# Layer one of a fused attention and two-layer MLP: the last gate moved across a step's border, the keys' maximum moved to the step's end, first operands made two chunks sooner, one transposed piece turned later

### What is the reference?

```python
q_s = softmax(q, over the head dimension)      # exp(q - max) / (sum + 1e-9)
k_s = softmax(k, over the sequence)            # exp(k - max) / (sum + 1e-9)
kv = np.einsum('bhsd,bhse->bhde', k_s, v)
x = np.einsum('bhsd,bhde->bhse', q_s, kv)      # then to 2304 x 512

h = x @ w_in                                   # layer one
r = np.maximum(h, 0.0)
x = (s * (r * r) + b) @ w_out

h = x @ w_in2                                  # layer two
sp = np.log1p(np.exp(h))                       # h itself above 20
out = (h * np.tanh(sp)) @ w_out2
```

### Which lines change?

On ScalarE, C21's affine step and high part of a layer-one step, and the late unit's exp, stand behind the next step's P1 copy (`finish_layer_one`), and the next block's high parts behind W_high. In step 0 C21's ReLU stands ahead of C22's gate. On VectorE C21's low part and the late unit's shift open the next step, and the late unit's maximum closes its own. The operands of block 0 are made from chunk 27 on, where it was 29, and three attention units (`EXTRA`) come two or three chunks sooner. On TensorE the late kv product, x product and the transposes of `turn` stand some products later in a step.

```diff
--- before.py
+++ after.py
@@ -222,10 +222,11 @@
             return a[:, f // GF, :, f % GF * P:(f % GF + 1) * P]
 
         START = {1: (1, 0), 4: (1, 1), 7: (1, 2), 10: (1, 3), 13: (2, 0), 16: (2, 1), 19: (2, 2), 22: (2, 3)}
-        EXTRA = {17: (4, 0), 20: (3, 0), 23: (4, 1), 24: (4, 2), 26: (4, 3), 27: (5, 0)}
+        EXTRA = {14: (4, 0), 17: (3, 0), 20: (4, 1), 23: (4, 2), 24: (4, 3), 25: (5, 0)}
         WIDE = (3, 5)
         Q_ORDER = [(0, p) for p in range(NP)] + [at for _, at in sorted((START | EXTRA).items())]
-        X_UNITS = ([(pos, p) for pos in range(3) for p in range(NP)] + [(3, 0)] + [(4, p) for p in range(NP)] + [(5, 0)])
+        X_UNITS = ([(pos, p) for pos in range(3) for p in range(NP)][:-1] + [(3, 0), (2, NP - 1)] +
+                   [(4, p) for p in range(NP)] + [(5, 0)])
         KV_OF = {0: 0, 1: 1, 2: 2, 4: 3}
 
         class Unit:
@@ -384,9 +385,9 @@
         USUAL_X = ({1: ("T1", "T3"), 2: ("T2", "T4")},
                    {2: ("B11", "T1"), 3: ("T2", "B22"), 4: ("T3", "B21"), 5: ("T4",)},
                    {3: ("B11", "T1"), 4: ("T2", "B22"), 5: ("T3", "B21"), 6: ("T4",)})
-        LATE_X = ({5: ("T1", "T3"), 6: ("T2", "T4")},
+        LATE_X = ({5: ("T1", "T3", "T2", "T4")},
                   {6: ("B11", "T1", "T2", "B22"), 7: ("T3", "B21", "T4")},
-                  {6: ("B11", "T1"), 7: ("T2", "B22", "T3", "B21", "T4")})
+                  {6: ("B11", "T1", "T2"), 7: ("B22", "T3", "B21", "T4")})
 
         def x_at(n, stage):
 
@@ -403,9 +404,9 @@
                     engine.wait_ge(z_taken_act, act_count(k - 2))
                     engine.wait_ge(z_taken_dve, dve_count(k - 2))
 
-        FIRST_X_T = {29: ("T1", "T3"), 30: ("T2", "T4")}
-        FIRST_X_HI = {30: ("B11", "T1"), 31: ("T2", "B22")}
-        FIRST_X_LO = {31: ("B11", "T1")}
+        FIRST_X_T = {27: ("T1", "T3"), 28: ("T2", "T4")}
+        FIRST_X_HI = {28: ("B11", "T1"), 29: ("T2", "B22"), 30: ("T3", "B21"), 31: ("T4",)}
+        FIRST_X_LO = {29: ("B11", "T1"), 30: ("T2", "B22"), 31: ("T3", "B21")}
         T_COUNT = {"T1": 1, "T3": 2, "T2": 3, "T4": 4}
 
         def load_q0(engine, n):
@@ -742,7 +743,7 @@
                 pos, f = c // FC, c % FC
                 if unit_at(c - 5):
                     (x_hi if unit_at(c - 5).pos == 1 else take_x)(unit_at(c - 5))
-                if c == 28:
+                if c == 26:
                     take_x(Unit(3, 0))
                 for n in (unit_at(c - 3), extra_at(c - 3)):
                     if n:
@@ -821,57 +822,69 @@
                 act.wait_ge(z_ready, z_count(k) + 1)
                 nc.scalar.activation(qbuf[:], Z[4], ACT.Copy).then_inc(turn_ready, 1)
 
+            def finish_layer_one(n):
+                affine(n, "C21")
+                G_high(n, "C21")
+                if late_unit(n):
+                    k_exp(late_unit(n))
+                if n == NJ:
+                    take_z(0, 4)
+
             for n in range(NSTEP):
                 k, j = divmod(n, NJ)
                 leave = n > 0 and j == 0
+                turning = leave and BLOCKS[k - 1][0] == 0
                 take_p(n, "P1")
-                if n == 0:
-                    for name in ("T3", "B21", "T4"):
-                        X_high(0, name)
+                if n and layer(n - 1) == 0:
+                    finish_layer_one(n - 1)
+                if n - 1 == 2 * NJ:
+                    take_z(1, 4)
                 take_p(n, "P5")
+                if n == NP + 1:
+                    take_x(Unit(5, 0))
                 take_p(n, "P6")
+                if turning:
+                    stage_turn(k - 1)
                 if n + 1 < NSTEP:
                     W_high(n + 1, 0)
                     W_high(n + 1, 1)
-                if leave and BLOCKS[k - 1][0] == 0:
-                    stage_turn(k - 1)
-                elif leave:
+                if layer(n) == 0:
+                    for name in x_at(n, 1):
+                        X_high(k + 1, name)
+                if n == NJ + 1:
+                    act.preload_act_table_set("mish")
+                if leave and not turning:
                     take_z(k - 1, 0)
                 gate(n, "C12")
                 G_high(n, "C12")
                 take_p(n, "P7")
-                if leave and BLOCKS[k - 1][0] == 0:
-                    take_z(k - 1, 0)
                 if leave:
                     take_z(k - 1, 2)
                 O_high(n)
+                if n == 0:
+                    relu21(n)
                 if late_unit(n - 1):
                     take_x(late_unit(n - 1))
-                if n == NP + 1:
-                    take_x(Unit(5, 0))
                 gate(n, "C22")
                 G_high(n, "C22")
+                if turning:
+                    take_z(k - 1, 0)
                 if layer(n):
                     mish(n, "C21")
                     mish(n, "C11")
                     G_high(n, "C21")
                     G_high(n, "C11")
-                else:
-                    relu21(n)
+                    if leave and not turning:
+                        take_z(k - 1, 4)
+                    for name in x_at(n, 1):
+                        X_high(k + 1, name)
+                else:
                     if n == 0:
                         take_y(TILES - 1)
+                    else:
+                        relu21(n)
                     affine(n, "C11")
                     G_high(n, "C11")
-                    affine(n, "C21")
-                    G_high(n, "C21")
-                if late_unit(n):
-                    k_exp(late_unit(n))
-                if leave:
-                    take_z(k - 1, 4)
-                for name in x_at(n, 1):
-                    X_high(k + 1, name)
-                if n == NJ + 1:
-                    act.preload_act_table_set("mish")
             for q in (0, 2, 4):
                 take_z(NB - 1, q)
 
@@ -1085,14 +1098,13 @@
                 if own:
                     q_max(own)
                     q_shift(own)
-                if c == 27:
+                if c == 28:
                     W_lower(0)
                 for name in FIRST_X_T.get(c, ()):
                     X_sum(0, name)
                 for name in FIRST_X_LO.get(c, ()):
                     X_lower(0, name)
-            for name in ("T2", "B22", "T3", "B21", "T4"):
-                X_lower(0, name)
+            X_lower(0, "T4")
 
             def sum12(n):
                 dve.wait_ge(bank_b_done, 3 * n + 2)
@@ -1130,25 +1142,27 @@
                 k, j = divmod(n, NJ)
                 leave = n > 0 and j == 0
                 first = layer(n) == 0
+                if n and layer(n - 1) == 0:
+                    G_lower(n - 1, "C21")
                 if late_unit(n - 1):
-                    kv_norm(late_unit(n - 1))
+                    k_shift(late_unit(n - 1))
                 sum12(n)
                 if first:
                     square_of(n, "C12")
+                if late_unit(n - 1):
+                    kv_norm(late_unit(n - 1))
                 if n + 1 < NSTEP:
                     W_lower(n + 1)
                 if leave:
                     take_z(k - 1, 1)
                 G_lower(n, "C12")
-                if late_unit(n):
-                    k_max(late_unit(n))
                 sum22(n)
                 if first:
                     square_of(n, "C22")
+                O_lower(n)
                 if n == 0:
                     for i in (1, 3):
                         take_y(TILES - 1, i)
-                O_lower(n)
                 sum11(n)
                 if first:
                     square_of(n, "C11")
@@ -1157,10 +1171,9 @@
                     take_z(k - 1, 3)
                 if first:
                     square_of(n, "C21")
+                    G_lower(n, "C11")
                     if late_unit(n):
-                        k_shift(late_unit(n))
-                    G_lower(n, "C11")
-                    G_lower(n, "C21")
+                        k_max(late_unit(n))
                 else:
                     G_lower(n, "C21")
                     G_lower(n, "C11")
@@ -1194,7 +1207,7 @@
                     pe.wait_ge(v_in0[n.p], 16)
                 else:
                     pe.wait_ge(kexp_done, n.ki - NP + 1)
-                    pe.wait_ge(x_ready, n.xi)
+                    pe.wait_ge(x_ready, n.xi - 1 if (n.pos, n.p) == (2, NP - 1) else n.xi)
                     pe.wait_ge(v_in, 16 * PAIR * (n.ki - NP + 1))
                 for j in range(J):
                     for h in range(PAIR):
@@ -1416,21 +1429,21 @@
             for n in range(1, NSTEP):
                 product(n, "P1")
                 down(n - 1, 0)
-                if late_unit(n - 1):
-                    kv_product(late_unit(n - 1))
+                if n == NP + 1:
+                    x_product(Unit(5, 0))
                 product(n, "P5")
                 product(n, "P6")
                 down(n - 1, 1)
+                if late_unit(n - 1):
+                    kv_product(late_unit(n - 1))
```

(6 more changed lines are left out.)

### Where does the old version spend its time?

One profiled execution on the slowest core, in us unless ns is written; L12 is line 12 of the kernel. 1 busy time (PEld: TensorE's weight loads), 2 busy tenths in 40 slices (PEclk: granted clock), 3 DMA queues, 4 the chain that ended last, 5 costly groups with the idle time before them and its releaser, 6 DMA issues.

```text
span 849.3 us, 11362 instructions
## 1 busy us (share of the span) xinstructions
PE 822.4 (97%) x4382; PEld 712.0 (84%) x4382; DVE 513.8 (61%) x761; ACT 481.7 (57%) x826; POOL 148.2 (17%) x191
## 2 busy tenths in 40 slices
PE   8999999999789999999999999999999999999998
PEld 6788888888677788788888889989989989898897
DVE  6887768756676567776767554553654644534433
ACT  5654334353456567677766665655656645645543
POOL 5100000010221221313122212112112121121110
PEclk9999999999999999999999999999999999999999
DMA  9922521210124213122313122122331131321212
GB/s 258 339 50 60 119 51 41 66 53 0 51 54 128 78 50 100 49 84 67 98 52 99 51 73 77 50 78 71 125 96 54 50 100 63 122 89 50 73 52 75
DMA packets 110166, 69.96 MB, mean 82 GB/s; under 512 B 47136, under 2 KB 96288, under 8 KB 110112
## 3 DMA queue, kind: packets, MB, share of 16 engines
q1 hardware_dynamic: 109152, 68.11, 27.3%
q10 hardware_dynamic: 960, 1.11, 0.5%
HBM read 64.49 MB, written 4.72 MB: 81 GB/s over the span
## 4 chain that ended last, share of the span: by engine, by line
PE 80%; DVE 8%; ACT 5%; issue 3%; DMA 2%; POOL 2%; SPq 0%; ACTq 0%; DVEq 0%; POOLq 0%
PE banks L1305 26%; PE banks L1345 24%; PE banks L1251 10%; PE banks L1269 10%; PE banks L1349 5%; DMA W_raw<-in_moe_w_in_dram 2%; PE banks L1234 2%; DVE hbuf L1117 1%; DVE W L995 1%; DVE O L1000 1%; ACT hbuf L797 1%; PE banks L1202 1%; PE banks L1215 1%; DVE G L1121 1%; ACT X_hi L694 1%
## 5 line engine op out<-in xcount | busy, mean ns | idle before, releaser
L1345 PE MATMUL banks<-O_hi,G 128*128 128x512 f32 x640 | 221.7, 394 | 1.3 <-DVE G L1121 1.0
L1305 PE MATMUL banks<-X_hi,W_hi 128*128 128x384 f32 (+1 forms) x560 | 185.1, 330 | 14.9 <-ACT cbuf L778 5.3
L1305 PE MATMUL banks<-X_hi,W 128*128 128x384 f32 (+1 forms) x560 | 182.2, 325 | 0.0
L1100 DVE TENSOR_TENSOR hbuf<-banks,cbuf 128x384 f32<-128x384 f32 (+1 forms) x40 | 21.2, 531 | 199.3 <-PE banks L1305 199.3
L1345 PEld LDWEIGHTS banks<-O_hi,G 128*128 128x128 f32 x640 | 120.4, 188 | 23.8 <-issue 2.1
L1305 PEld LDWEIGHTS banks<-X_hi,W_hi 128*128 128x128 f32 x560 | 105.4, 188 | 28.1 <-issue 12.8
L1345 PE MATMUL banks<-O,G 128*128 128x512 f32 x320 | 126.4, 395 | 0.0
L598 POOL TENSOR_TENSOR W_raw<-W_raw 128x256 f32<-128x256 f32 x40 | 32.6, 816 | 481.3 <-DMA W_raw<-in_moe_w_in_dram 443.8
L1121 DVE TENSOR_TENSOR G<-hbuf,G 128x384 fp32r<-128x384 f32 (+1 forms) x160 | 82.5, 528 | 38.8 <-ACT G L810 38.6
L1305 PEld LDWEIGHTS banks<-X_hi,W 128*128 128x128 f32 x560 | 105.4, 188 | 0.0
L1305 PE MATMUL banks<-T,W_hi 128*128 128x384 f32 (+1 forms) x320 | 104.1, 325 | 0.0
(11 more groups left out here) (118 smaller groups left out, 1310.2 us busy)
## 6 DMA issues: line engine op xcount, KB each, us to landing
O_raw<-in_moe_w_out_dram SPq DMA_DIRECT2D x40, 512.0 KB, 4.2
W_raw<-in_moe_w_in_dram SPq DMA_DIRECT2D x40, 256.0 KB, 2.7
W_raw<-in_moe_w_in_dram SPq DMA_DIRECT2D x80, 128.0 KB, 2.7
out_dram<-xy SPq DMA_DIRECT2D x18, 256.0 KB, 2.6
kbuf<-in_k_dram SPq DMA_DIRECT2D x24, 144.0 KB, 3.2
g_flat<-in_v_dram SPq DMA_DIRECT2D x24, 144.0 KB, 3.3
win_raw<-in_moe_w_in_dram SPq DMA_DIRECT2D x3, 1024.0 KB, 11.2
wout_raw<-in_moe_w_out_dram SPq DMA_DIRECT2D x3, 1024.0 KB, 12.7
```

Of the source, the lines that this page charges most:

```text
L1305: last = nc.tensor.matmul(bank_a(n) if on_a else bank_b(n), w[:, i, :], x[:, i, :], start=(name in ("P1", "P5", "P2") and i == 0 and m == ...
L1345: last = nc.tensor.matmul(Z[i], g2[:, f, a, cols], w[:, f, :], start=(j == 0 and f == 0 and m == 0), stop=(j == NJ - 1 and f == 1 and m == ...
```

### How fast was the old version?

| | before |
|---|---|
| time, median of 3 runs | 850.22 us (849.72 to 850.4) |
| time of the profiled execution | 851.08 us |
| its span | 849.3 us |
| TensorE (PE) busy | 822.4 us, 97% |
| VectorE (DVE) busy | 513.8 us, 61% |
| ScalarE (ACT) busy | 481.7 us, 57% |
| GpSimd (POOL) busy | 148.2 us, 17% |
| granted TensorE clock, mean | 0.994 |

### What did the forecast say?

TensorE, busy 822 of 849 us, could win only its gaps, about 19 us; the late all-reduce delaying GpSimd's sums was the main term. 850.2 - 14 + 17 = 853 us, 8 times in 10 between 841 and 860 us.

### What happened to the run time?

Change in run time: +1.6%.

| | before | after |
|---|---|---|
| time, median | 849.97 us (4 runs) | 863.53 us (863.32 to 864.36, 4 runs) |
| ratio to before, 95% interval | | 1.0162 [1.0144, 1.0179] |

The account below looks back on a forecast made before the run.

Parts of the forecast that it names:

- main step: Steps 0 to 3: keys' maximum closing the step delays GpSimd's all-reduce; steps of 21 us, 17 us lost over four steps.
- The first P1: Way into the first P1: 4.7 us of wait for B11's low part and about 1.5 us of clock won.
- the earlier ReLU: Step 0: C21's ReLU goes ahead of C22's gate, which saves 2.1 us.
- the earlier operands: First operands two chunks sooner: the first P1's 4.7 us wait goes, with about 1.5 us of clock behind it.
- 6 us back from step 5 on: From step 5, P1's copy no longer behind X_high and the last gate: about 6 us back from waits, turn and clock.
- The clock dip: From step 5 on: a dip worth 1.8 us, counted among the sources of the about 6 us back.

### Why was the prediction right in its direction and wrong in its size?

The forecast was 853 us (841 to 860), the measured time is 863.5 us. Its main step held, two others did not.

**The main cause, which was forecast: the keys' maximum at the step's end starts the all-reduce on GpSimd too late.** In the steps that carry the late attention units, the keys' maximum now closes the step on VectorE. The all-reduce that reads it starts behind the next step's P1 in place of before it, and after an all-reduce GpSimd takes up the weights' sums only some 8 us later. Those sums release W_high, the gates behind it in ScalarE's list, P7's copy and so P4 and the next P1. The prediction put this at 17 us over four steps, from steps of 21 us; measured, the four steps took 85.4 us in place of 68.8, a loss of 16.6 us, with steps 2 to 4 at 20.8 to 21.2 us. The terms held too: the all-reduce began 3.5 to 3.8 us after P1 in three of the four steps (forecast 3.8), its gap took 7.7 to 8.3 us (8.4), the sums 2.9 us (3.0), and from their end to the next P1 it was 6.2 to 6.5 us (6). Three tests show that this is the cause. With the maximum alone put back in the middle of the step the changed kernel took 852.0 us, 11.5 less. With the four all-reduces replaced by plain copies (which leaves out the maximum across partitions), and no instruction moved, it took 844.2 us, 19.3 less, while the same replacement in the kernel before gave 3.9 us. In the changed order the all-reduce thus costs 15.4 us more than in the old one, more than the whole loss of 13.6; putting the maximum alone back regained 11.5 us.

**The first P1, forecast well.** The prediction took 4.7 us of wait, 1.5 us of clock and 2.1 us for the earlier ReLU, together 8.3 us, off the way from the last chunk to step 1. From chunk 31's ReLU to step 0's C21 ReLU it became 8.95 us shorter, and to step 1's P1 on TensorE 8.8 us (22.95 to 14.12). That P1 waited no more for the ReLU, but the product behind it then waited 1.8 us for C22's low part, where it had waited 1.0.

**What the prediction left out: the price in the chunks.** It counted the earlier operands as a pure gain. They need attention units sooner, six of them by one to three chunks, and there TensorE met three new waits, 0.77, 1.55 and 0.91 us, ahead of chunk 16 and in chunks 26 and 27, and that stretch became 4.0 us longer. With this part of the change alone the kernel took 847.6 us beside 850.1, a gain of 2.5 us; its profiled execution won 6.6 us at the first P1 and lost 5.1 in the chunks.

**The step that failed: 6 us back from step 5 on.** The prediction read the waits of layer one's later steps as gone once P1's copy no longer stood behind X_high and the last gate. Those waits, 5.3 us, did go, and steps 9 to 14 became 2.9 us shorter. But C21's low part now stood behind the next block's operands on VectorE: in steps 6, 7 and 8 TensorE waited 1.35, 0.98 and 2.78 us for it, and the granted clock fell behind the last, as the row for 362 to 372 us shows (busy us and count of each engine, then the clock, 0.75, as a mean of the two levels of 1.2 and 2.4 GHz):

```profile
362.00:372.00 10.00, 7.22 (x30) 6.15 (x29) 5.44 (x6) 4.71 (x9) 4.30 (x4) 0.75 0.21 65
```

The clock dip that the prediction counted as won, 0.57 from 338 to 342 us in the kernel before, thus came again, behind this wait. Steps 5 to 8 became 3.6 us longer and the passage into layer two 0.8, so in place of -6 us the whole stretch gave +1.5. Turning that one order on VectorE won 2.5 us in steps 5 to 8 and lost 3.3 in steps 9 to 14 (866.1 us in all), so it was not the order alone: with that wait away, ScalarE stood at W_high for the weights' last sum (2.28 us in step 10, 1.41 in the changed kernel), and P7's copy, for which P4 waits, stood behind it and two X_high. What else stands behind the 1.1 us that are left of the 3.6 in steps 5 to 8 is open. The prediction took the idle time in the old trace for free, without asking which engine would be the next to be late.

The sum as it stands: forecast -8.3 - 6 + 17 = +2.7 us, measured -8.95 + 3.96 + 16.61 + 1.50 - 0.89 = +12.2 us, stretch by stretch in the profiled executions (the medians differ by 13.6); the -0.89 is an earlier start of the first chunk's ReLU, which no part of the change touches. The 9.5 us between the two are the chunks (4.0) and the stretch from step 5 on (7.5), less 0.7 at the first P1, 0.4 in steps 1 to 4 and 0.9 at the start.

Some readings in the prediction were slightly off, and none moves its sum by more than 1 us: TensorE was idle for 19.9 us between 190 and 480 us, of which the three rows shown for it hold 14.9; the all-reduce of step 4 started 1.6 us before the next P1, not 1.5; and the four steps took 16.3 to 18.0 us, not 16.3 to 17.6. That the weights had landed at 291.07 us is in the chain of waits of the kernel before (the line below), not in the rows that it names:

```profile
287.37 3.71 DMA W_raw<-in_moe_w_in_dram
```

What stays open: with the maximum put back, steps 1 to 4 still took 74.1 us, 5.4 more than before the change. Of these, 3.4 us lie between the ReLUs of steps 0 and 1, where TensorE waited 3.35 us for C22's low part in place of 0.99; in the kernel with copies and no all-reduce that wait was 1.8 us. The other 2.0 us lie in the next three steps. The kv product, the x product, the shift and the exp all stand elsewhere in the step, and no run here parts them.

### What carries over to other kernels?

An engine can be held much longer than its record says: read the gap to its next instruction, and place what blocks it so that the gap ends before the next work on the critical path is wanted. Here one 1.5 us reduction at the step's end in place of its middle cost 11.5 us, through an engine that is 17% busy. When work is pulled forward, price the place that it is pulled into, and for each wait that is to vanish name the engine that is late next.

### What did the runs show of the hardware?

The all-reduce over 96 partitions of 128 floats has a record of 0.85 us in the changed kernel (0.77 to 1.76 us in the kernel before and in the one with the maximum put back), and its result is out at once: VectorE's shift was released within 0.9 us of its start (236.91 to 237.79 us in the changed kernel, 0.62 us of waiting). Yet GpSimd's next instruction came 7.7 to 8.3 us after that start, four times of four, and 8.3 to 9.8 us in the kernel before and in the one with the maximum put back; behind a plain copy it came 0.45 us after the copy's start (237.45 to 237.90 us), in the one step of four in which it had no weights to wait for. What GpSimd does in that time the profile does not name.

VectorE and GpSimd were both slower where their work overlapped. In step 8 of the changed kernel VectorE's low part of 128x640 took 0.82 us alone (from 362.66 us) and 1.37 and 1.34 us (from 364.13 and 365.42 us) while GpSimd made the weights' sums, and those took 1.30 us where they took 0.73 elsewhere:

```profile
364.77 1.30 POOL L600 TENSOR_TENSOR W_raw<-W_raw 128x256 f32<-128x256 f32 x1
366.04 1.30 POOL L602 TENSOR_TENSOR W_raw<-W_raw 128x256 f32<-128x256 f32 x1
```

The Trainium skill, SBUF — State Buffer, "Who interferes with whom", says that a VectorE instruction with two SBUF inputs, as this low part is, contends with a GpSimd instruction that reads SBUF, through the port pair that the two engines share, and it calls the contention an exclusive lock. The trace agrees that the two contend (0.52 to 0.57 us longer each), and cannot tell a lock from a division of the port.

The time of the kernel with the maximum put back spread over 7.8 us in ten runs (846.85 to 854.61), with mean granted clocks from 0.990 to 0.998, where the changed kernel's four runs lay within 1.1 us.
